# Expert 0's input rows gathered early and completed by 0/1 products, and the output's zeros scattered to dropped tokens only

## The edit

Expert 0's columns are put together without waiting for all of x_rows. An extra count is made when the first 12 chunks are routed; as soon as these 12 are stored, GpSimd gathers expert 0's rows among them (three indirect DMAs) before it stores the last six chunks. TensorE transposes the gathered rows into four PSUM banks, one for each 128 of the 512 features, and adds to columns 192 to 383 the products of the last six chunks of x, which are still in SBUF, with 0/1 matrices that VectorE makes from their places; if the first 12 chunks fill fewer than 192 slots, the places that follow start at 192. The split into m_hi and m_lo then goes by feature block. Expert 0's full gather is still made, for the token ids and gates (and for its rows where the count is over 384). The warm-up products behind the retention go, and so do the fill of the output and the two waits ahead of the next weight loads. In place of the fill, 18 indirect DMAs on GpSimd scatter rows of zeros to the tokens that no expert keeps; the indices of kept tokens lie outside the output.

```diff
-            sp.wait_ge(filled, 1)
-            sp.wait_ge(xs_tr, NA)
             for i in range(len(w_early), W_ALL):
                 load_weights(i)
-                fill = i - len(w_early)
-                if fill < FILLS:
-                    sp.dma_start(out.rearrange("(p r) d -> p (r d)", p=C)[:, fill * FILL:(fill + 1) * FILL], zeros[:, :]
-                                 ).then_inc(out_zeroed, 16)
...
+            sp.wait_ge(out_zeroed, 16 * NCH)
...
-            stored_at = {c // 3 * 3 + 6 + c % 3: c for c in range(12)}
+            stored_at = {c // 3 * 3 + 5 + c % 3: c for c in range(EARLY)}
...
-            for c in range(len(stored_at), NCH):
-                store_row(c)
-
             def gather(e):

-                wait(pool, xs_tr, NA * e)
+                pool.wait_ge(xs_tr, NA * max(e, 1))
...
+            pool.wait_ge(first_row_made, 1)
+            pool.wait_ge(x_cleared, 3)
+            pool.wait_ge(x_stored, 16 * EARLY)
+            for g in range(NA):
+                pool.indirect_dma_start(
+                    out=x_gat[:, g, :].bitcast(i32), out_offset=None, in_=x_rows[:, :],
+                    in_offset=bass.IndirectOffsetOnAxis(ap=first_row[:, g:g + 1], axis=0),
+                    bounds_check=E * TOKENS - 1, oob_is_err=False).then_inc(x_come[g], 16)
+            for c in range(EARLY, NCH):
+                store_row(c)
             pool.wait_ge(fetch_made, 1)
-            pool.wait_ge(x_cleared, 3)
             pool.wait_ge(x_stored, 16 * NCH)
             gather(0)
             gather_second(0)
             gather(1)
+            pool.wait_ge(unserved_made, 1)
+            for c in range(NCH):
+                pool.indirect_dma_start(
+                    out=out[:, :], out_offset=bass.IndirectOffsetOnAxis(ap=unserved[:, c:c + 1], axis=0),
+                    in_=zeros[:, :], in_offset=None,
+                    bounds_check=TOKENS - 1, oob_is_err=False).then_inc(out_zeroed, 16)
             gather(2)
             gather_second(1)
-            pool.wait_ge(out_zeroed, 16 * FILLS)
...
+            def count_early():
+
+                pe.wait_ge(seen_made, first_group)
+                pe.matmul(early_ps, ones[:, :], seen[:, first_group, :], start=True, stop=True,
+                          skip_group_check=True).then_inc(early_made, 1)
+
+            def turn_first(g):
+
+                pe.wait_ge(x_come[g], 16)
+                for d in range(DC):
+                    last = pe.matmul(first_ps[d][:, g * C:(g + 1) * C], x_gat[:, g, d * TURN:d * TURN + 128], ident[:, :],
+                                     is_transpose=True, start=(g == 0), stop=False, skip_group_check=True)
+                last.then_inc(xs_tr, 1)
+
+            def spread_rows(c, d):
+
+                if d == 0:
+                    pe.wait_ge(spread_made, c - EARLY + 1)
+                return pe.matmul(first_ps[d][:, LATE:WA], x_nat[:, c, d * TURN:d * TURN + 128], spread[:, c - EARLY, :],
+                                 start=False, stop=(c == NCH - 1), skip_group_check=True)
...
+                        if last == EARLY:
+                            count_early()
...
+            pe.wait_ge(nat_copied, 2 * NCH - 2)
+            turn_first(0)
+            turn_first(1)
             count_before(len(ROUTED) - 2)
             turn_back(NCH - 1)
-            keep_warm(1, bank[0])
+            turn_first(2)
+            for d in range(DC):
+                spread_rows(EARLY, d)
             count_before(len(ROUTED) - 1)
             count_all()
-            keep_warm(5, bank[0])
-            pe.wait_ge(x_stored, 16 * NCH)
-            keep_warm(3, bank[0])
+            for d in range(DC):
+                for c in range(EARLY + 1, NCH):
+                    last = spread_rows(c, d)
+                last.then_inc(first_turned, 1)
...
-                pe.wait_ge(x_come[g], 16 * (e + 1))
+                pe.wait_ge(x_come[g], 16 * (e + 2))
...
-            for g in range(NA):
-                turn_gathered(0, g)
-
...
+                                with pe.If(e * (2 * PARTS) + half * PARTS + part < 1):
+                                    for g in range(NA):
+                                        pe.wait_ge(x_come[g], 32)
+                                        for d in range(DC):
+                                            last = pe.transpose(xs_ps[g][:, d * C:(d + 1) * C],
+                                                                x_gat[:, g, d * TURN:d * TURN + 128], ident[:, :])
+                                        last.then_inc(again_turned, 1)
+                                    pe.wait_ge(again_made, NA)
...
-            for g in range(NA):
-                xs_high(0, g)
+            for d in range(DC):
+                act.wait_ge(first_turned, d + 1)
+                act.activation(m_hi[:, d, 0:WA], first_ps[d][:, 0:WA], ACT.Copy).then_inc(first_hi_made, 1)
...
-                dve.tensor_copy(row_of[:, first:last], l_max[:, first:last]).then_inc(rows_made, 1)
+                if first < EARLY:
+                    dve.tensor_copy(row_of[:, first:last], l_max[:, first:last]).then_inc(rows_made, 1)
+                    return
+                spread_of(r)
+                link(dve.tensor_scalar(wrap[:, 0, first:last], l_max[:, first:last], wrap_limit[:, 0:1], wrap_by[:, 0:1],
+                                       ALU.is_lt, ALU.mult))
+                link(dve.scalar_tensor_tensor(out=wrap[:, 1, first:last], in0=l_max[:, first:last], scalar=CAP - 0.5,
+                                              in1=wrap[:, 0, first:last], op0=ALU.is_gt, op1=ALU.mult))
+                dve.tensor_tensor(row_of[:, first:last], l_max[:, first:last], wrap[:, 1, first:last], ALU.subtract
+                                  ).then_inc(rows_made, 1)
+
+            def take_early():
+
+                dve.wait_ge(early_made, 1)
+                dve.tensor_tensor(first_valid[:, :], early_ps[:, 0:1].broadcast_to((C, NA + NB)), place_of[:, 0, :], ALU.is_gt)
+                dve.tensor_copy(first_count[:, :], early_ps[:, 0:1]).then_inc(early_taken, 1)
+
+            def keep_early():
+
+                dve.wait_ge(early_taken, 1)
+                link(dve.tensor_scalar(gap[:, 0:1], first_count[:, :], -1.0, float(LATE), ALU.mult, ALU.add))
+                link(dve.tensor_scalar(gap[:, 1:2], gap[:, 0:1], 0.0, None, ALU.max))
+                dve.tensor_tensor(first_kept[:, :], first_valid[:, :], table[:, T_PAST:T_SPOT], ALU.max)
+                dve.tensor_scalar(wrap_limit[:, :], gap[:, 1:2], float(CAP), None, ALU.add)
+                dve.scalar_tensor_tensor(out=first_fetched[:, :], in0=first_valid[:, 0:NA], scalar=float(-NO_ROW),
+                                         in1=place_of[:, 0, 0:NA], op0=ALU.mult, op1=ALU.add)
+                dve.tensor_scalar(wrap_by[:, :], first_count[:, :], -1.0, float(CAP), ALU.mult, ALU.add)
+                link(dve.tensor_tensor(seen[0:1, first_group, 0:1], seen[0:1, first_group, 0:1], gap[0:1, 1:2], ALU.add))
+                dve.tensor_scalar(first_row[:, :], first_fetched[:, :], float(NO_ROW), None, ALU.add
+                                  ).then_inc(first_row_made, 1)
+                dve.tensor_scalar(first_over[:, :], place_of[:, 0, :], wrap_by[:, 0:1], None, ALU.add)
+
+            def spread_of(r):
+
+                first, last = ROUTED[r]
+                for c in range(first, last):
+                    dve.tensor_scalar(spread[:, c - EARLY, :], table[:, T_SPOT:T_QD], l_max[:, c:c + 1], None, ALU.is_equal
+                                      ).then_inc(spread_made, 1)
...
+                        if last == EARLY:
+                            take_early()
...
-                        weigh(r)
+                if n == EARLY + 2:
+                    keep_early()
+            weigh(len(ROUTED) - 2)
...
+            link(dve.tensor_tensor(first_wrapped[:, :], total_ps[:, 0:1].broadcast_to((C, NA + NB)), first_over[:, :],
+                                   ALU.is_gt))
+            link(dve.tensor_tensor(first_kept[:, :], first_kept[:, :], first_wrapped[:, :], ALU.max))
+            link(dve.tensor_tensor(valid[:, 0, :], valid[:, 0, :], first_kept[:, :], ALU.mult))
...
-                dve.wait_ge(xs_hi_made, NA * e + g + 1)
+                dve.wait_ge(xs_hi_made, NA * (e - 1) + g + 1)
-                    dve.wait_ge(x_come[g], 16 * (e + 1))
+                    dve.wait_ge(x_come[g], 16 * (e + 2))
...
-            for g in range(NA):
-                xs_low(0, g)
-            take_main_slots(0)
+            for d in range(DC):
+                dve.wait_ge(first_hi_made, d + 1)
+                last = dve.tensor_tensor(m_lo[:, d, 0:WA], first_ps[d][:, 0:WA], m_hi[:, d, 0:WA].bitcast(f32),
+                                         ALU.subtract)
+            last.then_inc(xs_made, NA)
+
+            link(dve.tensor_tensor(limit[:, :, :], onehot[:, :, :],
+                                   table[:, T_LIMIT:T_FIRST].unsqueeze(1).broadcast_to((C, NCH, E)), ALU.mult))
```

(92 more changed lines are left out.)

## What the kernel has to compute

```python
scores = scale * np.matmul(q, k.transpose(0, 1, 3, 2))        # q, k, v: (4, 8, 576, 64)
ret = scores * Dmat[None, :, :, :]                            # causal decay gamma_h ** (i - j)
attn = np.matmul(ret, v)                                      # retention, no softmax
x = attn.transpose(0, 2, 1, 3).reshape(2304, 512)
logits = x @ w_gate                                           # 8 experts
expert_idx = np.argmax(logits, axis=1)
gate_w = softmax(logits)[np.arange(N), expert_idx]
for i in range(N):                                            # capacity 576 per expert, in token order
    e = expert_idx[i]
    if counts[e] < capacity:
        disp[e, counts[e]] = x[i]; pos[i] = counts[e]; counts[e] += 1; keep[i] = True
h = np.maximum(np.einsum('ecd,edf->ecf', disp, w1), 0.0)      # w1: (8, 512, 1024)
y = np.einsum('ecf,efd->ecd', h, w2)                          # w2: (8, 1024, 512)
out[i] = gate_w[i] * y[expert_idx[i], pos[i]] if keep[i] else 0
```

## Where the time went without the edit

| what | before |
|---|---|
| time, median of 3 runs (lowest, highest) | 371.69 us (370.25, 374.38) |
| time of the profiled execution, and its span | 372.29 us, 370.2 us |
| TensorE busy in matmul | 336.9 us (91% of the span) |
| VectorE, ScalarE, GpSimd busy | 224.2, 169.9, 143.9 us |
| zero fill of the output | 8 DMAs of 576 KB, 6.5 us to landing (median) |
| mean of one scatter into x_rows on GpSimd, L338 | 1040 ns |
| mean of one 128x384 high part (L734) and low part (L965) | 492 ns, 558 ns |
| mean granted TensorE clock over the span | 0.971 |

### Profiler output for the unedited kernel

How to read it: one execution, slowest core, us unless ns; L and a number is a source line. 1 busy time by engine, 2 the same in 40 slices (tenths; PEclk the granted TensorE clock), 3 DMA queues, 4 the chain that set the end, 5 groups by cost and what they waited for, 6 DMA issues and landing times.

```text
span 370.2 us, 8699 instructions
## 1 busy us (share of the span) xinstructions
PE 336.9 (91%) x2881; PEld 314.7 (85%) x2882; DVE 224.2 (61%) x475; ACT 169.9 (46%) x333; POOL 143.9 (39%) x140
## 2 busy tenths in 40 slices
PE   6999999998657699769999999999999999999992
PEld 3899988897237699769999999999999998999992
DVE  1456788868225166653765666667686766667841
ACT  1443342334014265543555546546655665565641
POOL 2655576664453005140415054152343423710523
PEclk9999999999978699998999999999999999999997
DMA  7967999994549489533435555555555645550101
GB/s 300 352 247 260 370 317 327 344 348 125 204 101 344 177 277 336 181 124 101 168 137 185 169 179 188 170 185 184 168 192 167 218 138 208 177 170 2 65 0 57
DMA packets 23494, 73.71 MB, mean 199 GB/s; under 512 B 5786, under 2 KB 5786, under 8 KB 23456
## 3 DMA queue, kind: packets, MB, share of 16 engines
q1 hardware_dynamic: 15840, 57.40, 44.8%
q0 software_dynamic: 7328, 14.81, 11.5%
q10 hardware_dynamic: 288, 1.05, 0.7%
HBM read 63.79 MB, written 19.19 MB: 224 GB/s over the span
## 4 chain that ended last, share of the span: by engine, by line
PE 82%; issue 5%; DVE 5%; DMA 4%; ACT 2%; POOL 0%; POOLq 0%; ACTq 0%; DVEq 0%
PE bank L559 20%; PE bank L561 18%; PE bank L563 18%; PE bank L438 4%; PE bank L455 4%; PE bank L476 4%; PE bank L489 4%; PE bank L546 3%; PE bank L551 3%; PE bank L466 2%; DMA mask<-in_mask 2%; DVE w_lo L810 2%; DVE probs L790 1%; DMA x_rows<-x_nat,row_of 1%; DMA x_gat<-x_rows,fetch_row 1%
## 5 line engine op out<-in xcount | busy, mean ns | idle before, releaser
L559 PE MATMUL bank<-m_hi,w_hi 128*128 x512 | 157.9, 308 | 15.0 <-issue 10.8
L561 PE MATMUL bank<-m_hi,w_lo 128*128 x512 | 154.7, 302 | 0.0
L563 PE MATMUL bank<-m_lo,w_hi 128*128 x512 | 154.7, 302 | 0.0
L559 PEld LDWEIGHTS bank<-m_hi,w_hi 128*128 128x128 f32 x512 | 98.2, 192 | 20.3 <-issue 20.1
L810 DVE TENSOR_TENSOR w_lo<-w_raw,w_hi 128x512 fp32r<-128x512 f32 x128 | 90.0, 703 | 37.6 <-ACT w_hi L680 36.4
L561 PEld LDWEIGHTS bank<-m_hi,w_lo 128*128 128x128 f32 x512 | 98.2, 192 | 0.0
L563 PEld LDWEIGHTS bank<-m_lo,w_hi 128*128 128x128 f32 x512 | 98.1, 192 | 0.0
L680 ACT ACTIVATE w_hi<-w_raw 128x512 fp32r<-128x512 f32 x128 | 80.1, 626 | 20.6 <-PE bank L563 20.1
L366 POOL DMA_INDIRECT x_gat<-x_rows,fetch_row x24 | 27.2, 1135 | 99.7 <-DVE slot_gate L927 90.4
L965 DVE SCALAR_TENSOR_TENSOR m_lo<-bank,m_hi 128x384 fp32r<-128x384 f32 x64 | 35.7, 558 | 49.4 <-ACT m_hi L734 48.0
L734 ACT ACTIVATE m_hi<-bank 128x384 fp32r<-128x384 f32 x64 | 31.5, 492 | 61.2 <-PE bank L563 61.2
(11 more groups left out here) (78 smaller groups left out, 331.3 us busy)
## 6 DMA issues: line engine op xcount, KB each, us to landing
w_raw<-in_weights SPq DMA_DIRECT2D x64, 512.0 KB, 3.3
qk_raw<-in_qk SPq DMA_DIRECT2D x18, 512.0 KB, 5.5
kv_raw<-in_kv SPq DMA_DIRECT2D x17, 512.0 KB, 6.9
out<-zeros SPq DMA_DIRECT2D x8, 576.0 KB, 6.5
x_gat<-x_rows,fetch_row POOLq DMA_INDIRECT x40, 3.8
out<-y_nat,slot_id POOLq DMA_INDIRECT x40, 2.7
kv_raw<-in_kv ACTq DMA_DIRECT2D x1, 512.0 KB, 5.0
mask<-in_mask ACTq DMA_DIRECT2D x1, 512.0 KB, 7.0
```

Of the source, the lines that this page charges most:

```text
L559: pe.matmul(dst[:, 0:n], w_hi[slot][:, k, :], m_hi[:, row, cols].rearrange("p a n -> p (a n)"), start=(k == 0), stop=False)
L561: pe.matmul(dst[:, 0:n], w_lo[slot][:, k, :], m_hi[:, row, cols].rearrange("p a n -> p (a n)"), start=False, stop=False)
L563: last = pe.matmul(dst[:, 0:n], w_hi[slot][:, k, :], m_lo[:, row, cols].rearrange("p a n -> p (a n)"), start=False, stop=(k == DC - 1))
```

## Expected

TensorE was taken to set the end, except between the retention and the experts, where the chain leaves it. The sum was given as 371.7 - 9 (earlier start) - 4 (second gain) = 358.5 us, range 353 to 365.

## Measured

Run time went up by 0.58%.

| what | before | changed |
|---|---|---|
| time, median of 20 runs each (lowest, highest) | 371.07 us (368.04, 377.45) | 373.24 us (371.31, 383.01) |
| ratio to before, 95% interval | 1 | 1.0058 (1.0035 to 1.0081) |
| profiled execution, span | 372.29 us, 370.2 us | 372.46 us, 370.7 us |

The changed kernel is some 2 us slower, where 358.5 us was forecast.

What follows compares the result with a forecast made beforehand.

Steps and rivals of the forecast that it cites:

- earlier start: Between retention and experts: HBM round trip off the path, first expert product at about 100.5 to 101.5 us, some 9 us saved.
- priced at nothing: GpSimd in expert 0: 18 scatters of zeros cost an estimated 23 us, within 27.4 us of idling; nothing on the path.
- the next gather is wanted late: GpSimd's queue behind the scatters of zeros: next gather not needed soon, so the scatters add nothing to the path.
- assumed at 95.5 us: End of the retention: early gathers ahead of the last transposes push the last count from 93.9 to about 95.5 us.
- its way to the other side: Early gathers contending with weight loads hold TensorE's queue 6 us, 0/1 products at half clock, expert 0's stall stays: 373 us.
- Six products of 512 columns took 2.74 us: Behind the last count: basis for 0.17 us per 0/1 product of 192 columns, 2.6 us for 15 behind the first feature block.
- The second gain: Expert 0 and the stretch behind: less fill and earlier weight loads give back 3 to 7 us of waiting, clock included; counted 4.

## Review

### Why the prediction was wrong

The forecast was 358.5 us, 9 us from an earlier start of the experts and 4 us from a smoother first stage. The change measured 373.24 us, 0.6% above the kernel before. Two terms of the sum failed, and together they are nearly all of the 15 us between forecast and result: the scatters of zeros, priced at nothing, cost 6.6 us, and the earlier start gave 1.2 us where 9 were counted, 7.8 us too little. The first is shown by one edit. The cause of the second is shown in part.

**The main cause of a result above the kernel before: the place of the scatters.** The 18 scatters of zeros stood in GpSimd's queue ahead of expert 1's second gather, and through VectorE they stopped TensorE. The prediction put their price at nothing on the path: 23 us of issue would fit into 27 us in which GpSimd idled, and "the next gather is wanted late". The 24 us of issue were as estimated. The steps that failed are the overlap and the claim that nothing behind the scatters is wanted soon. Only a third of them ran in the idle stretch, which lasted from 114.7 to 142.0 us in the kernel before: they stood behind the gather of expert 1, which now waited until 129.0 us for a step of VectorE that the change itself had put later, so they ran from 134.0 to 158.2 us. And two gathers stood behind them, not one, of which the second one of expert 1 is wanted early: VectorE takes its ids in the middle of expert 1's first half. It stood still for 9.9 us, TensorE then waited 3.6 us in one piece, and the granted clock of 163 to 170 us was 0.72. With the same scatters behind those gathers the ratio to the kernel before went from 1.0058 to 0.988, which is 6.6 us, VectorE's wait was gone, TensorE did not stop and the clock was 1.00 in that window. An idle stretch of a queue was read as free, without asking what stands ahead of the new work and behind it in the queue, and who waits for it. Putting the scatters ahead of expert 1's gather, into the idle stretch itself, was not tried. The kernel before stood still at the same place too, for 2.97 us, and that stop is gone once the scatters are moved; so part of the 6.6 us may be a gain that the scatters hid, and not time that they added. Even with them moved the kernel is only 1.2% faster than before; the rest of the miss is the next term.

**The earlier start was 1.2 us, not 9.** The path through x_rows was taken off: between the last count and the first expert product the time fell from 16.4 to 8.5 us, where the forecast had 5 to 6. But the last count was assumed at 95.5 us and came at 100.6 (93.9 before). That is 5.1 us later than assumed, the larger part of what is missing. Of the whole delay of 6.7 us half, 3.3 us, comes from the stores into x_rows being issued one chunk earlier. The kernel before with that alone lost 3.3 us up to the last count and 3.2 us of time. GpSimd then waited 26.5 us ahead of stores whose row numbers were not ready, and the scalings for the next chunk stood behind them. The other half was not taken apart. VectorE's added instructions alone do not stretch the last chunks: with only the stores put back, and all of these instructions in place, chunks 12 to 18 ran at the pace of before (28.0 us; 27.8 before, 30.7 in the change). What is left is the two together, and 0.9 us in which TensorE does early transposes and 0/1 products between the last chunk's value products and the last count.

**The early gather did not get off the path when the stores were put back.** With the stores one chunk later the last chunks of the retention ran at their old pace, but the gathers came among the weight loads and TensorE waited 7.7 us for them: 1.5% slower than before, by two executions. The prediction had named this as its way to the other side, and it is real in that kernel, though not in the change itself, where TensorE waited only 0.5 us. With the transposes moved behind the last count as well, and the scatters of zeros out of the way, the last count came at 96.7 us and the first product not before 112.4 us.

**A term was half its size.** The 0/1 products, which complete expert 0's columns, were priced by "Six products of 512 columns took 2.74 us". Those are six rows of the timeline for three products: an f32 product leaves two rows. One product of 192 columns takes 0.33 us, not 0.17. The 20 behind the last count took 6.75 us in one piece, 40 rows. The 15 of them behind the first feature block, counted at 2.6 us, are 5.1 us by that. These 2.5 us are most of what the stretch behind the last count has above its forecast.

**What was not priced.** Slots 175 to 191 stay empty, so expert 0's count passes from 272 to 288 columns; its products come every 0.132 us instead of 0.124, over 192 products some 1.5 us. With the late rows from slot 176 on they came every 0.124 us again and the time was 0.6% lower; how much of that is the columns is open, since TensorE's wait at expert 1 happened to be shorter in that trace as well.

**The second gain came out near its size, in part by luck.** With the scatters of zeros out of the way the stretch from the first product to the transposes of expert 2 was 60.3 us in the fastest execution, against 65.0 before, so 4.8 us were saved where 4 were counted. With the stores and the early transposes moved as well it was 62.7 us, so 2.4 us. The reason given, a fetch held up by the zero fill and the weights in expert 0, is borne out for a smaller part. TensorE's stop in expert 0 went from 5.9 to 4.2 us without any fill, so the fill makes at most 1.7 us of it; the DMA engines were 98% busy during the stop before and 69% during this one. What the stop waits for is not shown. A DMA queue that the profile calls "instruction" moved one load of some 16 KB within the stop in every kernel of this case, 0.6 to 2.7 us before TensorE went on. The Trainium skill's page "Runtime: NRT & Kernel Launch", under "Instruction fetch mechanics", says that a taken branch out of the window of loaded code forces a fetch before execution goes on; the stop falls on the loop's second pass and holds such a load, which agrees with that, and no run here shows the fetch as its cause. The other 3 us come from a second stop of TensorE at 164 us, which the kernel before has and the kernel with the scatters moved does not. That gain was not forecast. In the kernel before the same queue moved a load at 165.0 us, in the middle of that stop, and in the kernel with the scatters moved none between 153 and 170 us; why the loads fall otherwise was not tried.

### What to carry to other kernels

Before putting work into an idle stretch of an in-order queue, list what stands ahead of it there, since it starts only behind that, and what stands behind it, and for each item who waits for it in which other queue: 24 us of cheap instructions cost 6.6 us more in one place than a few lines further down. An earlier issue is only earlier if its operands are there; a store moved forward of its row numbers holds all that the queue does for others. Take the price of an operation from a row whose count is known from the code, since one product may be two rows.

### What the runs showed of the hardware

A VectorE instruction on 128x3 elements took 2.99 us, from 83.88 to 86.87, while GpSimd ran two operations of 128x512 from 84.55 to 86.83; in the three kernels with the stores one chunk later the same instruction took 0.17 us (88.25 in one of them). The end of the long one falls on the end of GpSimd's second operation. The Trainium skill's page "SBUF — State Buffer", under "SBUF: two separate sides", says that VectorE and GpSimd share a pair of ports under an exclusive lock, that whichever starts first gets it for its whole instruction, and that the other blocks. The end of the long instruction agrees with that, over two operations of GpSimd in a row. Its start does not: VectorE's record begins 0.67 us before GpSimd's first operation. That the port is the cause is therefore not shown.

An indirect scatter cost GpSimd 1.06 us of issue, with 0.30 us to the next one, although here no token is over the capacity and nothing is written: 18 of them took 24.2 us, as much for each as a scatter that moves 128 rows (1.04 us).
